# Recurrence of a linear attention kernel: suffix products of group 1 in the third decay buffer, zeros of the rows on GpSimd

**Profile.** How to read it: one execution, slowest core, us unless ns; L and a number is a source line. 1 busy time by engine, 2 the same in 40 slices (tenths; PEclk the granted TensorE clock), 3 DMA queues, 4 the chain that set the end, 5 groups by cost and what they waited for, 6 DMA issues and landing times. The chain is left out here.

```text
span 1482.5 us, 40880 instructions
## 1 busy us (share of the span) xinstructions
PE 1294.8 (87%) x16814; PEld 1177.1 (79%) x16814; DVE 936.5 (63%) x1619; ACT 656.1 (44%) x1453; POOL 278.1 (19%) x238
## 2 busy tenths in 40 slices
PE   4468788787989873999999999999949999999998
PEld 3357576666767663999999999999938888888987
DVE  8969485784837007577887878878734444455433
ACT  3334343343543222366776766667613332333332
POOL 1015251432522211211111111111033022020000
PEclk9988787887889975799999999999979999999999
DMA  8572535536242302678777787788612011010000
GB/s 232 137 165 92 144 123 127 171 110 155 87 111 86 113 26 66 186 229 266 229 239 255 222 267 221 248 243 234 218 56 60 19 37 52 3 53 18 0 18 18
DMA packets 158556, 197.77 MB, mean 133 GB/s; under 512 B 62581, under 2 KB 117085, under 8 KB 158429
## 3 DMA queue, kind: packets, MB, share of 16 engines
q1 hardware_dynamic: 133492, 147.96, 33.5%
q10 hardware_dynamic: 19657, 29.90, 6.6%
q0 software_dynamic: 5280, 18.03, 4.3%
HBM read 171.53 MB, written 24.31 MB: 132 GB/s over the span
## 5 line engine op out<-in xcount | busy, mean ns | idle before, releaser
L347 DVE TENSOR_TENSOR prod<-Tl,Lt 128x1 f32<-128x1 f32 (+30 forms) x186 | 143.9, 774 | 59.5 <-DMA Lt<-lscr 53.4
L1295 DVE TENSOR_TENSOR gf<-psM,low 128x512 f32<-128x512 f32 x96 | 66.3, 691 | 181.2 <-ACT low L1333 169.5
L1333 ACT ACTIVATE low<-psM 128x512 f32<-128x512 f32 x96 | 57.5, 599 | 244.4 <-PE psM L1391 223.7
L1001 PE MATMUL psE<-w2h,hh 128*128 128x320 f32 x496 | 155.7, 314 | 0.0
L1003 PE MATMUL psE<-w2h,hl 128*128 128x320 f32 x496 | 153.3, 309 | 0.0
L1002 PE MATMUL psE<-w2l,hh 128*128 128x320 f32 x496 | 153.2, 309 | 0.0
L986 PE MATMUL psE<-xh,w1h 128*128 128x256 f32 x496 | 141.3, 285 | 1.9 <-DVE xh L835 1.9
L987 PE MATMUL psE<-xl,w1h 128*128 128x256 f32 x496 | 141.1, 284 | 0.0
L988 PE MATMUL psE<-xh,w1l 128*128 128x256 f32 x496 | 141.0, 284 | 0.0
L1088 POOL DMA_INDIRECT xs<-xrow,src x62 | 60.9, 983 | 409.5 <-PE psE L970 371.0
L835 DVE TENSOR_TENSOR w2l<-w2t,w2h 128x320 fp32r<-128x320 f32 x248 | 121.9, 492 | 17.5 <-ACT w2h L830 17.5
(11 more groups left out here) (184 smaller groups left out, 3125.3 us busy)
## 6 DMA issues: line engine op xcount, KB each, us to landing
w2t<-in_w_dram SPq DMA_DIRECT2D x31, 1280.0 KB, 6.8
w1t<-in_w_dram SPq DMA_DIRECT2D x31, 1024.0 KB, 8.7
w1t<-in_w_dram SPq DMA_DIRECT2D x62, 256.0 KB, 9.4
Vd<-in_vG_dram ACTq DMA_DIRECT2D x44, 320.0 KB, 5.3
ysort<-ys SPq DMA_DIRECT2D x31, 320.0 KB, 4.9
RV<-in_rvE_dram ACTq DMA_DIRECT2D x44, 208.0 KB
P<-in_wR_dram SPq DMA_DIRECT2D x24, 209.6 KB
U<-in_wE_dram SPq DMA_DIRECT2D x24, 209.6 KB
```

The lines of the kernel that those rows point to most:

```text
L347: mark(nc.vector.tensor_tensor(prod[:, 0:t, 0:t], Tl[:, 0:t, CH - t:CH], Lt[:, t:t + 1, CH - t:CH].to_broadcast([128, t, t]), ALU.mult))
L1001: mm(o, hh[:, f, sl], w2h[:, f, :], start=(f == 0), stop=False)
```

**Starting point.**

| | us |
|---|---|
| median of 3 runs | 1484.06 (1479.6 to 1484.7) |
| profiled execution | 1484.37, span 1482.5 |
| VectorE busy in 0 to 37 / 37 to 74 / 74 to 111 / 111 to 148 | 30.40 / 34.47 / 25.63 / 35.86 |
| TensorE busy in the same stretches | 14.80 / 17.66 / 24.87 / 31.75 |
| DMA share in the same stretches | 0.81 / 0.54 / 0.70 / 0.29 |
| granted TensorE clock in the same stretches | 1.00 / 1.00 / 0.86 / 0.86 |

**Reference program.**

```python
def _attn_ref(r, k, v, w, a, b):
    B, H, S, D = r.shape                      # 4, 8, 768, 40
    state = np.zeros((B, H, D, D), dtype=np.float32)
    for t in range(S):
        y[:, :, t] = np.einsum('bhd,bhde->bhe', rt, state)
        Sa = np.einsum('bhde,bhe->bhd', state, at)
        state_decay = state * wt[:, :, None, :] - np.einsum('bhd,bhe->bhde', Sa, bt)
        state = state_decay + np.einsum('bhd,bhe->bhde', vt, kt)
```

**Change tried.** The suffix products of group 1 are loaded into, and scanned in, `U[:, 2]`, and those of the other groups stay in P. SyncE issues that load after KT of group 0 and ahead of the decays of group 1, without a wait. P is loaded for group 2 at the place where U[:, 2] was loaded for group 2, and U[:, 2] at the place where P was, after the wait that group 1's suffix products are used up. The zeros of xT are written by GpSimd after those of TT instead of by VectorE between the products of groups 0 and 1.

```diff
@@ -86,7 +86,7 @@
         xT = sb("xT", [128, NB, 4, SC])
         xo = sb("xo", [128, 2, DM])
 
-        names = ("l_c l_nz l_p l_p0 l_p1 l_p2 l_p3 l_u0 l_u1 l_u2 l_a0 l_a1 l_a2 l_b0 l_b1 l_k0 l_k1 l_r0 l_r1 l_r2 l_g0 l_g1 "
+        names = ("l_c l_nz l_p l_p0 l_p1 l_p2 l_p3 l_q0 l_q1 l_q2 l_q3 l_u0 l_u1 l_u2 l_a0 l_a1 l_a2 l_b0 l_b1 l_k0 l_k1 l_r0 l_r1 l_r2 l_g0 l_g1 "
                  "l_lw l_lane l_tw l_t0 l_t1 l_x0 l_x1 "
                  "z_v z_g e_A e_B e_K v_P v_U v_end v_dve v_inv v_y v_S "
                  "o_S o_y p_X p_Gv p_G p_Str p_P p_tok p_rows p_PT p_S p_y p_Gp "
@@ -98,6 +98,9 @@
         def slot(k):
             return k // 4, k % 4
 
+        def suffixes(s):
+            return U[:, 2] if s == 1 else P
+
         def grams(k):
             s, c = slot(k)
             return s + (1 if c < 2 else 2) < NS_
@@ -126,13 +129,19 @@
                 for p in range(2):
                     sp.dma_start(Vd[:, b2, p, :, :], vG[k][:, p]).then_inc(q[f"l_g{b2}"], 16)
 
-            def suffix_in(s):
+            def suffix_free(s):
                 sp.wait_ge(q["e_B"], 2 * s)
                 sp.wait_ge(q["e_K"], s)
                 sp.wait_ge(q["v_U"], 4 * s)
                 sp.wait_ge(q["v_end"], s)
+
+            def suffix_in(s):
+                if s == 2:
+                    suffix_free(1)
+                elif s > 2:
+                    suffix_free(s)
                 for h in range(4):
-                    sp.dma_start(P[:, 4 * h:4 * h + 4, :], wR[s][:, 4 * h:4 * h + 4, :]).then_inc(q["l_p" if s > 1 else f"l_p{h}"], 16)
+                    sp.dma_start(suffixes(s)[:, 4 * h:4 * h + 4, :], wR[s][:, 4 * h:4 * h + 4, :]).then_inc(q["l_p" if s > 1 else f"l_{'pq'[s]}{h}"], 16)
 
             def wide_a(s):
                 for c in range(4):
@@ -181,32 +190,32 @@
                     if s:
                         sp.wait_ge(q["p_PT"], 4 * (s - 1) + 2 * j + 2)
                     else:
-                        sp.wait_ge(q["z_g"], 1)
+                        sp.wait_ge(q["z_g"], 2)
                     for h in range(4):
                         sp.dma_start(TT[CH * h:CH * h + CH, 2 * j:2 * j + 2, :, :, CH * h:CH * h + CH].rearrange("p c a b t -> p (c a b) t"),
                                      back[h, :, 16 * j:16 * j + 16, :]).then_inc(q[f"l_t{j}"], 16)
 
-            for h in range(4):
-                sp.dma_start(P[:, 4 * h:4 * h + 4, :], wR[0][:, 4 * h:4 * h + 4, :]).then_inc(q[f"l_p{h}"], 16)
+            suffix_in(0)
             decays(0)
             wide_a(0)
             wide_b(0)
             wide_k(0)
+            suffix_in(1)
             decays(1)
-            suffix_in(1)
             out_half(0, 0)
             out_half(0, 1)
             to_lanes(0)
             wide_k(1)
             chunk(0)
             chunk(1)
-            decays(2)
+            suffix_in(2)
             out_half(1, 0)
             out_half(1, 1)
             from_lanes(0)
             to_lanes(1)
             to_blocks(0)
-            suffix_in(2)
+            suffix_free(2)
+            decays(2)
             for k in range(NK):
                 s, c = slot(k)
                 if c == 0 and s + 2 < NS_:
@@ -231,6 +240,7 @@
         @block.gpsimd
         def _(pool):
             nc.gpsimd.memset(TT[:, :, :, :, :], 0.0).then_inc(q["z_g"], 1)
+            nc.gpsimd.memset(xT[:, :, :, :], 0.0).then_inc(q["z_g"], 1)
             tt = nc.gpsimd.tensor_tensor
 
             def make_A(s, j):
@@ -316,12 +326,13 @@
                 need()
                 for h in range(4):
                     if s < 2:
-                        dve.wait_ge(q[f"l_p{h}"], 16 * s + 16)
-                    nc.vector.tensor_tensor_scan(flat(P[:, 4 * h:4 * h + 4, :]), flat(P[:, 4 * h:4 * h + 4, :]),
+                        dve.wait_ge(q[f"l_{'pq'[s]}{h}"], 16)
+                    t = flat(suffixes(s)[:, 4 * h:4 * h + 4, :])
+                    nc.vector.tensor_tensor_scan(t, t,
                                                  start[:, :], 0.0, ALU.mult, ALU.add).then_inc(q["v_P"], 1)
                 dve.wait_ge(q["v_P"], 4 * (s + 1))
                 nc.vector.tensor_copy(Wend[:, s % 3, :].rearrange("p (h b) -> p h b", b=NB),
-                                      P[:, :, SC].rearrange("p (b h) -> p h b", b=NB)).then_inc(q["v_end"], 1)
+                                      suffixes(s)[:, :, SC].rearrange("p (b h) -> p h b", b=NB)).then_inc(q["v_end"], 1)
                 dve.wait_ge(q["v_end"], s + 1)
 
             def prefix(s):
@@ -329,7 +340,7 @@
                 for h in range(4):
                     if s or h:
                         dve.wait_ge(q["v_U"], 4 * s + h)
-                    mark(nc.vector.reciprocal(start[:, 0:NB * (SC + 1):SC + 1], P[:, 4 * h:4 * h + 4, SC]))
+                    mark(nc.vector.reciprocal(start[:, 0:NB * (SC + 1):SC + 1], suffixes(s)[:, 4 * h:4 * h + 4, SC]))
                     need()
                     nc.vector.tensor_tensor_scan(flat(U[:, s % 3, 4 * h:4 * h + 4, :]), flat(U[:, s % 3, 4 * h:4 * h + 4, :]),
                                                  start[:, :], 0.0, ALU.mult, ALU.add).then_inc(q["v_U"], 1)
@@ -387,13 +398,13 @@
                     if j == 0:
                         dve.wait_ge(q[f"l_b{s}"], 64)
                     t = BT[:, s, 2 - 2 * j:4 - 2 * j, :, :]
-                    tt(t, t, P[:, :, 64 - 64 * j:128 - 64 * j].rearrange("p g (c t) -> p c g t", c=2), ALU.mult).then_inc(q["e_B"], 1)
+                    tt(t, t, suffixes(s)[:, :, 64 - 64 * j:128 - 64 * j].rearrange("p g (c t) -> p c g t", c=2), ALU.mult).then_inc(q["e_B"], 1)
 
             def make_K(s):
                 dve.wait_ge(q[f"l_k{s}"], 64)
                 for c in range(4):
                     t = KT[:, s, c, :, :].rearrange("p (h b) t -> p h b t", b=NB)
-                    i = nc.vector.tensor_tensor(t, t, P[:, :, CH * c:CH * c + CH].rearrange("p (b h) t -> p h b t", b=NB), ALU.mult)
+                    i = nc.vector.tensor_tensor(t, t, suffixes(s)[:, :, CH * c:CH * c + CH].rearrange("p (b h) t -> p h b t", b=NB), ALU.mult)
                 i.then_inc(q["e_K"], 1)
 
             suffix(0)
@@ -401,8 +412,7 @@
             prefix(0)
             make_AB(0)
             make_K(0)
-            nc.vector.memset(xT[:, :, :, :], 0.0).then_inc(q["z_v"], 1)
-            dve.wait_ge(q["z_v"], 4)
+            dve.wait_ge(q["z_v"], 3)
             suffix(1)
             prefix(1)
             make_AB(1)
@@ -728,7 +738,8 @@
                     pe.wait_ge(q["a_G"], 8 + c - 1)
                 lb(1, c)
             pe.wait_ge(q["a_G"], 12)
-            pe.wait_ge(q["z_v"], 4)
+            pe.wait_ge(q["z_v"], 3)
+            pe.wait_ge(q["z_g"], 2)
             lkv(0)
             gv(0)
             for k in range(NK + 1):
```

**Effect.** The kernel needs nearly the same time, 0.45% less.

The kernel with the change took 1474.01 us (median of 14 runs, 1466.92 to 1484.22), the kernel before on the same chips 1478.72 us (14 runs, 1474.71 to 1487.80); the ratio is 0.9955, 95% interval 0.9933 to 0.9976. The profiled execution had a span of 1472.1 us, against 1482.5.

A forecast was written before the change was run, and what follows sets the result against it. VectorE was taken to set the pace where the change acts, with TensorE waiting. 5.2 us at the start and 2 us from group 2's early load made together 7 us: 1477 us, range 1470.5 to 1482.

The forecast's parts named there:

- VectorE sets the pace up to the last product of group 1, and TensorE waits for it: At the start, TensorE idles 22.6 us until VectorE's last product of group 1; VectorE's gains before that move the recurrence forward.
- The zeros give 1.76 us and the waits of the scans 3.4 us, 5.2 us together: Before group 0's inversion: xT's zeros go to idle GpSimd, 1.76 us; four scan waits on the load vanish, 3.4 us.
- The decays of group 1 land before their scan, at about 31 us, though they now come later: Behind the pulled load, group 1's decays land some 3.4 us later (an estimate), still before their scan at about 31 us.
- The lane load may cost up to 1 us: Lane load behind the pulled load: needed at about 43 us instead of 48.5, it may cost up to 1 us.
- The early load of group 2 brings about 2 us: The 6.4 us wait before group 2's suffix scans goes; TensorE's products limit the gain to 2.9 us, 2 us taken.
- A collision of the load that was moved ahead with other transfers, and a lower granted clock: Other side: pulled load collides with operands and lane scratch, inversion starts no earlier, TensorE's clock drops; 1487 us.

**Why the prediction was right in its time, and where its terms were wrong.**

The main cause: the load of group 1's suffix products no longer waits until group 0's products have been used up. With that wait and the old place of the load (behind the decays of group 1) put back, and the other buffer, the zeros on GpSimd and the early load for group 2 kept, the kernel took 1481.07 us, 1.0001 of the kernel before; the same kernel and load order without the wait took 1474.34 us, 0.9965 of it. With the changed loads and buffers alone, the zeros still on VectorE, the time was 0.9947 of the kernel before. In the traces the inversion of group 0 begins at 48.53, 50.20 and 53.03 us in the three kernels whose load waits (mean 50.6), and at 44.51, 45.19, 45.81, 46.15 and 46.38 us in the five whose load does not (mean 45.6): 5 us apart, of which the change in the first pair of traces shows only 2.15.

Forecast was 1477 us from 1484.06, so 0.48% less; measured was 0.45% less by the ratio of all runs (interval 0.24 to 0.67%), and 0.32% by the medians (1474.01 us against 1478.72). The 3 us by which the time came out under the forecast are no gain of the change: the kernel before itself took 5.3 us less over 14 runs than over the three that the forecast started from. Step by step:

- *VectorE sets the pace up to the last product of group 1, and TensorE waits for it.* This held. TensorE's wait fell from 22.6 to 19.7 us.
- *The zeros give 1.76 us and the waits of the scans 3.4 us, 5.2 us together.* The total about held on the mean of the traces, but the split did not. The zeros moved alone gave 1479.82 us, 0.9992 of the kernel before, since the scans then only waited longer for the same load, 7.2 us. Everything but the zeros gave 1473.59 us, 0.9947, no less than the whole change. So counting the zeros as a gain beside the wait was the wrong step.

  The traces show the same from the end of group 0's products to the inversion, a distance that leaves out how late those products were. With the zeros on VectorE it is 23.5 us with the wait and 19.8 without it, so the early load is worth 3.7 us. With the zeros on GpSimd and the load ahead of the decays it is 18.7 to 19.4 us, so the zeros bring 0.4 to 1.1 us of their 1.76: about 1 us is then waited for the next loads (1.1 and 0.9 us for the decays of group 1 in two traces, 0.84 us for its BT and 0.28 us for the lanes in the third).

  The wait's worth was also read from one trace, in which the loads ran at 252 GB/s between 10 and 22 us. With the zeros on GpSimd, removing it at the same place in the queue brings 4.1 us at 224 and 227 GB/s (23.9 against 19.8), and all changed loads bring 6.1 us where the waiting kernel ran at 208 and the whole change at 215 and 218 GB/s (25.5 against 19.3 and 19.4). That the total came out near 5.2 us is in part luck.
- *The decays of group 1 land before their scan, at about 31 us, though they now come later.* This failed by a little in the two traces of the whole change, at 215 and 218 GB/s: their scans waited 1.1 and 0.9 us. In the two other traces with the load ahead of the decays, at 235 and 236 GB/s, they waited for nothing.
- *The lane load may cost up to 1 us.* It cost 0.28 us in the trace with the earliest inversion, and nothing in the others of its kind.
- *The early load of group 2 brings about 2 us, as TensorE's products at the end of the next chunk absorb most of the 6.4 us.* The mechanism was right: VectorE then waited 5.97 us for those products. The size was too large: with that load put back to its old place alone, S0T, which VectorE writes at the end of group 0, came 106.3 us after the start of the inversion instead of 105.2 and 105.6, and the kernel took 1473.24 us, 0.9959, no more than the whole change. Over all eight traces that distance is 102.9 to 107.2 us, the longest in the kernel that has the early load of group 2 but waits for that of group 1, so even the 1 us is not shown.
- *A collision of the load that was moved ahead with other transfers, and a lower granted clock, could make it slower.* Neither cost time that shows. The low load rate of the first trace after looked like such a collision, but the kernel with the old order and only the zeros moved had the lowest rate of all, 208 GB/s. The granted clock from 111 to 148 us was lower, 0.82 against 0.86 before, but its mean over the profiled execution was 0.922 against 0.916.

What stays open: TensorE's last use of TT (the matrix of inverses), near the end of the recurrence, starts at 535.8, 533.9 and 531.3 us in the kernels whose load waits, and at 529.5 or before in the five others (521.5 at the earliest). That is a mean difference of some 8 to 9 us, more than the 5 us at the inversion, and the medians of these five lie 4.7 to 8.1 us under those of the kernel before. The traces of one kind already differ by 4.6 and 8 us there, so the extra may be chance; no run was made for it.

**What to carry to other kernels.**

A load that waits for its buffer paid twice here when the loads ran slowly: at 208 GB/s it was issued 2.5 us later than at 252 GB/s, and its first part took 6.7 us to be there instead of 3.4. So a free buffer elsewhere (here one slot of a rotating tile that is not needed until later) is worth more than one fast trace shows. Work that an engine does while it would wait for a load anyway is not a gain when it moves to another engine (here 1.76 us of zeros, 0.9992 alone); test such parts one at a time. And removing a wait ahead of a later meeting point with another engine moves it to that point: look for the next wait on that engine before counting it.

**What was not expected of the hardware.**

The load rate between 10 and 22 us, where the loads of group 0 and the constants fill the queues of all these kernels and the DMA share is 0.91 to 0.92, differed by a fifth between executions: 252, 215, 218, 208, 236, 235, 224 and 227 GB/s. Four of these (218, 208, 236, 235) come from one chip, and the old load order has both the highest and the lowest, so neither the chip nor the order alone sets it. The two kernels in which VectorE writes the zeros have the two highest rates, 252 and 236 GB/s, the second by only 1 GB/s; with one trace of each kernel it stays open whether GpSimd's zeros, written before 10 us, have a part in that. One trace of each kernel gave 2.15 us where the mean of three against five gave 5.

A product of 225 elements per lane on VectorE took 6.33 us while GpSimd worked, and the reduction of its output, between two such products, 0.39 us. Timeline after, VectorE (the first row with GpSimd idle), then GpSimd (POOL):

```profile
...
53.86 0.39 DVE L358 TENSOR_TENSOR prod<-Tl,Lt 128x225 f32<-128x225 f32 x1
...
115.72 6.33 DVE L358 TENSOR_TENSOR prod<-Tl,Lt 128x225 f32<-128x225 f32 x1
...
122.08 0.39 DVE L362 TENSOR_REDUCE Tl<-prod 128x15 f32<-128x225 f32 x1
...
122.51 0.43 DVE L358 TENSOR_TENSOR prod<-Tl,Lt 128x256 f32<-128x256 f32 x1
...
115.03 2.31 POOL L250 TENSOR_TENSOR AT<-AT,U 104x1024 f32<-104x1024 f32 x1
117.29 2.19 POOL L256 TENSOR_TENSOR BT<-BT,P 104x1024 f32<-104x1024 f32 x1
119.43 2.37 POOL L279 TENSOR_TENSOR Gpb<-Gpb,neg_m 128x1024 f32<-128x1024 f32 x1
...
```

The same product took 0.39 us in the inversion of group 0. Here it ends just after the third GpSimd instruction (121.80 us), 6.33 us after it began; the next one, of 256 elements, takes 0.43 us. In the trace before the product took 6.14 us, and in the six other traces of this study 4.00 to 4.02 us. The Trainium skill, page "SBUF — State Buffer", section "Who interferes with whom", says that a VectorE instruction with two SBUF inputs contends with a GpSimd instruction that reads SBUF, that the later one is blocked while the other runs, and that a reduction is not affected. The trace agrees on both kinds, and shows the block lasting over three GpSimd instructions in a row.
